# A two-layer mixture kernel: another order of work in the first stage, and transposes of the expert tiles joined

### What is the reference?

```python
# B=8, H=8, S=512, Ns=32, D=64
scores = scale * x @ state.T;  scores -= scores.max(-1)
a = exp(scores);  a /= a.sum(-1) + 1e-09
xread = a @ state                            # 512 rows for each b, h
scores2 = scale * state @ x.T;  scores2 -= scores2.max(-1)
a2 = exp(scores2);  a2 /= a2.sum(-1) + 1e-09
sread = a2 @ x                               # 32 rows for each b, h
t = concatenate([xread, sread], axis=2)      # -> 8*544 = 4352 tokens of 512
r = maximum(t @ w_in, 0);  y = (r * r) @ w_out               # 512 -> 2048 -> 512
# second layer: cosine logits against 8 embeddings / tau, argmax, softmax gate
h = maximum(y[mask] @ w1[e], 0)              # 512 -> 1024
out[mask] = gate_w[mask, None] * (h @ w2[e]) # 1024 -> 512
```

### What was edited?

Five things: the warm-up products are redistributed; ScalarE splits weight chunk 0 before job 11 and chunk 1 between the two exponentials; unit 0's two token jobs (16, 17) come before unit 1's transpose (15); eps is one column, broadcast; VectorE builds entry 1's first state block before the maxima. In the expert tiles the transposes of the gathered rows stand directly behind those of the hidden activations, and ScalarE copies them before its relu.

```diff
-FIRST_ORDER = (0, 8, 1, 2, 3, 9, 10, 4, 11, 12, 7, 15, 16, 17, 18, 19)
+FIRST_ORDER = (0, 8, 1, 2, 3, 9, 10, 4, 11, 12, 7, 16, 17, 15, 18, 19)
-WARM_FIRST = 14
-WARM_AFTER = {8: 4, 4: 2, 12: 10, 7: 3, 15: 2, 19: 4}
+WARM_FIRST = 5
+WARM_AFTER = {8: 5, 2: 2, 4: 1, 12: 14, 7: 2, 15: 2}
...
-        eps_1 = sb("eps_1", [P, TT * UH])
+        eps_1 = sb("eps_1", [P, 1])
...
@@ TensorE, expert_tile
                 transpose_h(t)
+                transpose_x(t + 2, i)
                 expert_hidden(t + 1, 1 - i, k_next)
-                transpose_x(t + 2, i)
                 expert_out(t, i, k)
...
@@ ScalarE, first stage
             for k in FIRST_ORDER:
+                if k == 11:
+                    split_weights(0)
                 if k == 7:
                     exp_states(0, 4)
-                    split_weights(0)
+                    split_weights(1)
                     exp_states(0, UJOBS + 4)
-                    split_weights(1)
                 job(0, k)
...
@@ ScalarE, expert_tile
+                copy_x(t + 2, i)
                 relu(t + 1)
-                copy_x(t + 2, i)
...
@@ VectorE, by_state
-                    seq.link(nc.vector.tensor_tensor(L.sm[:, :], L.sm[:, :], eps_1[:, :], ALU.add))
+                    seq.link(nc.vector.tensor_tensor(L.sm[:, :], L.sm[:, :], eps_1[:, :].broadcast_to([P, TT * UH]), ALU.add))
...
@@ VectorE, moe_block
-                    if a is not None and f % UJOBS == 0:
+                    if a is not None and f % UJOBS == 0 and (f or not is_first(b)):
                         build_state(a, f // UJOBS)
...
@@ VectorE, first stage
                 if k == 7:
                     for g in range(UNITS):
                         by_state(0, g * UJOBS + 4)
-                job(0, k)
+                    job(0, 15)
+                if k != 15:
+                    job(0, k)
+            build_state(1, 0)
```

### What does the profiler show before the change?

One profiled execution on the slowest core, in us unless ns is written; L12 is line 12 of the kernel. 1 busy time (PEld: TensorE's weight loads), 2 busy tenths in 40 slices (PEclk: granted clock), 3 DMA queues, 4 the chain that ended last, 5 costly groups with the idle time before them and its releaser, 6 DMA issues.

```text
span 1394.4 us, 23724 instructions
## 1 busy us (share of the span) xinstructions
PE 1360.2 (98%) x6903; PEld 1105.9 (79%) x6904; DVE 621.4 (45%) x1311; ACT 538.7 (39%) x861; POOL 213.2 (15%) x324
## 2 busy tenths in 40 slices
PE   7999999999999999999999999689999999999997
PEld 5877787787787887877878888678888878888886
DVE  5445545544544544454454356853222274223521
ACT  3554434435344445335334354143122163222521
POOL 3110000000000000000000000433232363324532
PEclk9999999999999999999999999799999999999999
DMA  4441101001001001000000000552111164312211
GB/s 109 138 107 32 36 12 47 15 1 46 15 1 46 16 6 40 16 15 31 15 0 31 1 31 1 197 174 99 45 45 38 45 224 146 105 38 100 97 40 40
DMA packets 67268, 78.11 MB, mean 56 GB/s; under 512 B 44673, under 2 KB 44705, under 8 KB 67233
## 3 DMA queue, kind: packets, MB, share of 16 engines
q1 hardware_dynamic: 49920, 39.84, 9.4%
q0 software_dynamic: 9984, 28.34, 6.1%
q10 hardware_dynamic: 7328, 9.49, 2.0%
HBM read 59.81 MB, written 18.89 MB: 56 GB/s over the span
## 4 chain that ended last, share of the span: by engine, by line
PE 94%; DVE 3%; issue 1%; ACT 1%; DMA 0%; POOL 0%; ACTq 0%; DVEq 0%; POOLq 0%
PE PS L649 27%; PE PS L633 26%; PE PS L742 15%; PE PS L768 15%; PE PS L753 2%; PE PS L570 1%; PE PS L611 1%; PE PS L724 1%; PE PS L594 1%; PE PS L588 1%; DVE sel_b L1354 1%; PE PS L618 1%; PE PS L555 1%; PE PS L599 1%; PE PS L603 1%
## 5 line engine op out<-in xcount | busy, mean ns | idle before, releaser
L1157 DVE TENSOR_TENSOR g_lo<-relu_g,g_hi 128x512 fp32r<-128x512 f32 (+1 forms) x144 | 95.5, 663 | 393.0 <-ACT g_hi L896 392.9
L883 ACT ACTIVATE relu_g<-PS 128x512 f32<-128x512 f32 (+1 forms) x144 | 82.7, 574 | 410.1 <-PE PS L633 396.6
L649 PE MATMUL PS<-wout_hi,g_hi 128*128 128x512 f32 x544 | 224.4, 413 | 2.0 <-DVE g_lo L1157 1.8
L633 PE MATMUL PS<-xt_hi,win_hi 128*128 128x512 f32 (+1 forms) x576 | 218.2, 379 | 0.0
L633 PE MATMUL PS<-xt_hi,win_lo 128*128 128x512 f32 (+1 forms) x576 | 217.8, 378 | 0.0
L633 PE MATMUL PS<-xt_lo,win_hi 128*128 128x512 f32 (+1 forms) x576 | 217.6, 378 | 0.0
L649 PE MATMUL PS<-wout_hi,g_lo 128*128 128x512 f32 x544 | 213.2, 392 | 0.0
L649 PE MATMUL PS<-wout_lo,g_hi 128*128 128x512 f32 x544 | 212.3, 390 | 0.0
L1165 DVE CUSTOM_DVE_ANT_0 junk<-y_sb,emb 128x512 bf16<-128x512 f32 x256 | 176.2, 688 | 6.3 <-DVE logit_blk L1165 2.0
L649 PEld LDWEIGHTS PS<-wout_hi,g_hi 128*128 128x128 f32 x544 | 102.4, 188 | 42.6 <-issue 22.0
L742 PE MATMUL PS<-we_hi,xg_hi 128*128 (+1 forms) x312 | 124.9, 400 | 2.3 <-DVE xg_lo L1403 1.6
(11 more groups left out here) (222 smaller groups left out, 1810.4 us busy)
## 6 DMA issues: line engine op xcount, KB each, us to landing
we_raw<-in_moe_w_dram SPq DMA_DIRECT2D x28, 1024.0 KB, 5.5
moe_rows<-y_sb ACTq DMA_DIRECT2D x32, 256.0 KB, 2.2
x_tok<-in_x_dram SPq DMA_DIRECT2D x60, 128.0 KB, 2.6
y_sb<-in_moe_w_in_dram POOLq DMA_DIRECT2D x8, 512.0 KB, 3.8
y_sb<-in_moe_w_out_dram POOLq DMA_DIRECT2D x8, 512.0 KB, 3.8
emb<-in_moe_expert_emb_dram SPq DMA_DIRECT2D x4, 512.0 KB, 4.1
x_g<-moe_rows,gather_idx POOLq DMA_INDIRECT x42, 3.6
gate_g<-gates,gather_idx POOLq DMA_INDIRECT x40, 2.3
```

The source lines that it names most:

```text
L633: last = nc.tensor.matmul(PS[:, f % 2, 0:n], w[:, c, f * P:(f + 1) * P], v[:, c, 0:n], start=(m == 0), stop=(m == 3 * CD - 1))
L649: last = nc.tensor.matmul(PS[:, YB + t, :], v[:, f % 2, t * P:(t + 1) * P], w[:, f, :], start=(f == 0 and m == 0), stop=(f == CF1 - 1 and ...
L883: nc.scalar.activation(relu_t[:, 0:n], PS[:, f % 2, 0:n], ACT.Relu).then_inc(relu_done, 1)
L1157: nc.vector.tensor_tensor(g_lo[:, f % 2, 0:n], g_full[:, 0:n], g_hi[:, f % 2, 0:n].bitcast(F32), ALU.subtract).then_inc(glo_done, 1)
```

### How fast was the old version?

| | |
|---|---|
| profiled execution | 1396.12 us |
| its span | 1394.4 us |
| PE busy | 1360.2 us (98%) |
| DVE busy | 621.4 us (45%) |
| ACT busy | 538.7 us (39%) |
| POOL busy | 213.2 us (15%) |
| chain that ended last | PE 94%, DVE 3%, issue 1%, ACT 1% |

### What did the forecast say?

TensorE bounds the kernel almost throughout; the change acts in the first 35 us, where one entry's attention passes between engines. Gains of 1.6, 0.8, 1.9, 1.1 and 1 us sum to 6.4 us: 1390.4 us, range 1387.4 to 1394.0.

### Did it help?

The edit saved 0.58% of the run time.

The changed kernel takes 1388.6 us (median of five runs, 1388.31 to 1389.52) against 1396.76 us before (five runs beside it, 1396.07 to 1397.26). The ratio is 0.9942 with a 95% interval of 0.9931 to 0.9954: 8.2 us faster. The profiled executions have spans of 1394.4 and 1386.5 us, a difference of 7.9 us, and it is these 7.9 us that can be followed through the traces.

The account below looks back on a forecast made before the run.

Parts of the forecast that it names:

- warm-up products: Start of unit 1: nine fewer warm-up products give little, because the token loads set that start.
- state block: Next block's state built before the maxima: TensorE's 1.61 us wait goes, about 0.5 us returns for g_lo; 1.1 us gained.
- clock: TensorE passes in the first 35 us get shorter if the full clock is held better: 1 us, an estimate.
- eps adds: VectorE's adds, held by GpSimd, are freed by earlier splits and one-column eps: second gains 1.6 us, first 0.8 us.
- token products: Token matrix's eight passes, 3.79 us after unit 1's last transpose: half now run during unit 1's normalisation, 1.9 us gained.
- Expert transposes joined: Expert tiles: four to eight transposes add 0.44 us, 0.11 us each; no fixed price per group, so nothing saved.

### Why was the prediction right in its direction and its total, and which of its steps were wrong?

Forecast was 1390.4 us, in a range of 1387.4 to 1394.0 us; the kernel takes 1388.6 us. The place was right: 6.0 us of the 7.9 us between the two profiled spans are gained ahead of the first outer products, and the dense blocks behind carry them to the end unchanged. The single terms were not: each was off, by 0.6 to 1.8 us and in both directions, so it is in part luck that their total of 6.4 us came so near to 7.9 us.

The main cause is that in the first 38 us TensorE waits less and no longer falls to half clock. The largest single part is the clock: in the kernel before it was 0.50 from 23 to 29 us, behind two idle times of 2.10 and 2.15 us, and this cost about 2.3 us, an estimate from the stretches compared below. The path of the first stage can be followed through both traces at four points. Before:

```profile
10.95 1.09 PE L588 MATMUL PS<-ident,x_tok 128*128 128x128 f32 x8
...
23.19 1.09 PE L618 MATMUL PS<-ident,x_head 128*128 128x128 f32 x4 [2.15 <-DVE x_head L1135]
...
29.51 1.29 DVE L1066 TENSOR_TENSOR xt_lo<-PS,xt_hi 128x512 fp32r<-128x512 f32 x2 [0.42 <-ACT xt_hi L826]
...
37.98 0.48 PE L649 MATMUL PS<-wout_hi,g_hi 128*128 128x512 f32 x1
```

After (with 10.08 us for the first point and 31.96 us for the last):

```profile
21.88 0.66 PE L618 MATMUL PS<-ident,x_head 128*128 128x128 f32 x4
...
25.17 1.29 DVE L1067 TENSOR_TENSOR xt_lo<-PS,xt_hi 128x512 fp32r<-128x512 f32 x2 [0.71 <-ACT xt_hi L826]
```

| point of the path | before | after | gained since the point above | forecast |
|---|---|---|---|---|
| unit 1's row transposes start (L588) | 10.95 | 10.08 | 0.87 | "little" (warm-up products) |
| unit 1's last transposes start (L618) | 23.19 | 21.88 | 0.44 | 2.4 (eps adds), ahead of this point |
| the token matrix's low part is written (xt_lo) | 30.80 | 26.46 | 3.03 | 1.9 (token products) and 1 (clock) |
| the first outer products start (L649) | 37.98 | 31.96 | 1.68 | 1.1 (state block) |
| the expert tiles, first to last | 458.2 long | 456.4 long | 1.8 | nothing |

The first dense product, which starts 5.53 us earlier, is not on this path in either kernel: behind xt_lo it runs through VectorE and ScalarE, before to the state block and the second group of hidden products, and after to g_lo.

The 3.03 us divide by a further measurement. With the job order and the weight splits put back and the idle time in front filled with warm-up products, the stretch from L618 to xt_lo took 5.28 us (22.36 to 27.64) in the old order at full clock. The kernel before took 7.61 us and the changed kernel 4.58 us. So about 2.3 us are the clock and 0.7 us the order. The order takes nearly all of this back one row higher: unit 1's last transposes start at 21.88 us in the changed kernel, where TensorE is still in unit 0's token products, and at 21.28 us with the old order put back. The 0.44 us there are therefore about 1.0 us from the eps adds less 0.6 us from the order. By part, the first stage gained about 2.3 us by the clock, 1.7 us by the state block, 1.0 us by the adds, 0.9 us by the warm-up products and 0.1 us by the order itself.

Each part was also put back into the changed kernel, and the start of the first outer products read:

- **The next entry's state block ahead of the maxima.** The forecast took the 1.61 us wait in the trace before and allowed 1.1 us; 1.68 us were gained. Put back alone it cost 3.41 us, and the kernel took 1391.3 us: TensorE idled 2.67 us, and the following twelve products took 4.14 us in place of 2.72 us at a granted clock of 0.66. In the kernel before, the clock held at 1.00 through the 1.61 us wait, so the rest of the 3.41 us is no part of the measured gain. The wait was right and its size too small; that a longer one would bring the clock down was left out.
- **Token jobs ahead of unit 1's transpose.** The forecast gave 1.9 us, half of the 3.79 us of eight passes. Put back alone the order cost 0.09 us, which is within the scatter. The 3.79 us were a half-clock figure; at full clock the passes take 1.99 us, and only 0.74 us of idle time stood there to be filled.
- **The eps adds.** The forecast expected both to be freed, 1.6 and 0.8 us. The second was: 1.81 to 0.17 us. The first grew from 1.09 to 1.64 us, since GpSimd's second subtract, which moved from 19.63 to 15.84 us and so further than the forecast 1 to 3 us, now holds that one. Saying that GpSimd starts earlier and stopping there was the mistake; the question is which VectorE instruction it meets next. The one-column eps does nothing: with a full tile the adds took 1.64 and 0.18 us. Of the 2.4 us, about 1.0 us came; with the weight splits put back alone the cost was 0.46 us, since the new order has TensorE busy until 21.88 us anyway.
- **The clock.** The forecast had it as a guess of 1 us; it was worth about 2.3 us. No single part put back brought the half clock of this stretch back. Order and splits put back at once did: the outer products started 2.63 us later and the kernel took 1391.33 us, because then TensorE idles 2.38 us ahead of unit 1's transposes and the token products run at 0.50 of the clock, 3.68 us for eight passes. With that idle time filled by warm-up products the passes took 1.99 us and 1.45 us came back.
- **Fewer warm-up products in front.** The forecast called them worth little, "because the token loads set the start of unit 1". With the old counts put back alone, unit 1's row transposes started at 11.24 us in place of 10.08 us, the outer products 1.15 us later, and the kernel took 1391.27 us. The old front kept TensorE in unit 0's scores when the rows had already landed; the wait for DMA that the trace before shows at this point covered only the weight load. The loads do set this start in the changed kernel, and did not in the old one.
- **Expert transposes joined.** The forecast was "Nothing there". It read the price of a transpose group from the delay of the next product's start and found no fixed part. The price stands behind that start: the 24 products behind a group take 5.50 us, and 5.45 us when they follow other products. From the first tile to the last this makes 1.8 us (458.2 against 456.4 us), and with the tiles put back alone the kernel took 1391.08 us.

Put back one at a time or in the pair, the parts come to 3.41, 2.63 and 1.15 us, 7.19 us where 6.02 us were gained. The table shows where the 1.2 us come from: the state block costs 1.7 us more alone than it gained, the warm-up products 0.3 us more, and the pair 0.8 us less than the 3.47 us of its two rows, as the clock fell later in that run (unit 1's last transposes still took 0.63 us) than in the kernel before (1.09 us).

The hold of VectorE is what "GPSIMD Engine Reference" of the Trainium skill, section "1. Specifications", describes: the two engines share SBUF interfaces, and VectorE's instructions with two SBUF inputs are among those that contend. The trace agrees: an add of 128x16 with two SBUF inputs took 1.09 to 1.82 us when it began under a GpSimd subtract and 0.17 us without, and a reduction of 128x512 with one input took 0.67 us although it ran under the same subtract.

The two levels of the clock are those of the Trainium skill's page "TensorE: Matmul & The Clock Gate", section "Part 1: The HAM clock gate (the "warmup" mystery)": 1.2 GHz after idle time, 2.4 GHz when busy. The trace agrees: the same eight passes took 3.68 us at 0.50 behind an idle stretch, and 1.99 us at 1.00 once it was filled.

### What carries over to other kernels?

Before a duration goes into a sum, read the granted clock of its window: a price taken at half clock (3.79 us) is not there to be saved once the clock holds (1.99 us), and a wait can cost more than its length if the clock falls behind it (the late state block: 2.67 us of idle time, and then 1.42 us more in the twelve products behind it). A size found by putting a part back into the new kernel is not its share of the gain: the same state block cost 3.41 us one way and gained 1.68 us the other. Parts of a change that each shorten the same idle stretch should be undone together as well as singly: the job order and the weight splits cost 0.09 and 0.46 us alone and 2.63 us together. When a GpSimd operation is moved, look up which two-input VectorE instruction it will lie over at its new place.

### What was unexpected in the hardware?

- Length of the idle time alone does not tell whether the clock falls: it was at 1.00 behind 2.63 us of idle time with the old warm-up counts, and at 0.50 after 2.38 us with order and splits put back.
- A 128x16 add on VectorE that began under a GpSimd subtract took 1.09 to 1.82 us, by how much of the subtract was left, and ended 0.03 to 0.05 us behind it in every run, whatever the form of its second operand.
- From the routing's first products (L703) to the first expert tile's transposes (L753) the same instructions took 41.7 to 42.7 us in different runs, and this difference of 1 us is as large as several of the parts above. Its cause was not looked for.
